# Selection compares on the vector engine, held-back loads, a dense finish by row block, and a row sum moved by the vector engine

### What does this kernel compute?

```python
# attention: q, k, v (2, 8, 576, 64), f (2, 8, 576)
scores = scale * np.matmul(q, k.transpose(0, 1, 3, 2))
log_f = np.log(np.clip(f, 0.0001, 1.0))
cum = np.cumsum(log_f, axis=-1)
scores = np.where(causal, -1e9, scores + cum[:, :, :, None] - cum[:, :, None, :])
attn = np.exp(scores - np.max(scores, axis=-1, keepdims=True))
attn = attn / (np.sum(attn, axis=-1, keepdims=True) + 1e-09)
x = np.matmul(attn, v)                 # then (1152, 512)
# experts: w1 (8, 512, 1024), w2 (8, 1024, 512), capacity 288
logits = x @ w_gate; expert_idx = np.argmax(logits, axis=1)
# disp[e, c]: the c-th token of expert e, in token order, up to the capacity
h = np.maximum(np.einsum('ecd,edf->ecf', disp, w1), 0.0)
y = np.einsum('ecf,efd->ecd', h, w2)
# out[i] = gate_w[i] * y[expert_idx[i], pos[i]] for the tokens kept, else 0
# dense: w_in (512, 2048), w_out (2048, 512)
h = x @ w_in
g = np.where(h >= 1, h, np.where(h <= -1, 0.0, (h + 1) ** 2 / 4))
out = g @ w_out
```

### What was edited?

- GpSimd no longer builds the selection matrices. VectorE does: four ahead of the rest of the routing arithmetic, the others one behind each low part. ScalarE now scales all ten rows to be scattered, five of which were VectorE's.
- At the start, the loads of head pair 1 wait until pair 0 and its decays have landed, V of pair 0 goes behind them, pair 2 and V of pair 1 move further back, and `f` is loaded ahead of K of pair 0. The filler products (`spin`) stay in the first step alone.
- The second head's row sums of the joint tile are moved from partitions 64-127 to 0-63 by VectorE's own instruction; the product with `shift`, and its waits, go.
- In the last column group of the dense block, the two last `hidden` stand together, and the last three products are ordered by row block, so that blocks 0, 1 and 2 end one after the other. ScalarE copies block 1, VectorE blocks 0 and 2.
- Half loads begin two chunks earlier (`LATE` is 4 E + 2), so chunk 4 E + 3 is cut within the dense iterations, and the first gated part no longer waits for it.
- The second cut of chunk 3 in expert 0 goes from `m` = 4 to `m` = 5; the zeroing of `y_t` covers columns 288 to 1151 alone.

```diff
@@ -207,7 +207,7 @@
         NCHUNK = 4 * E + 8
-        LATE = 4 * E + 4
+        LATE = 4 * E + 2
         DENSE_SLOT = [4, 0, 1, 2, 3, 5, 6, 7]
@@ -241,8 +241,7 @@
-            before = 4 * E + 1 if g == LATE else g - 1
-            wait_cut(eng, before, part)
+            wait_cut(eng, g - 1, part)
             src, n, _ = chunk(g)
@@ -351,14 +350,16 @@
             load_pair(0)
+            sp.wait_ge(f0_in, 16)
+            sp.wait_ge(qk_in[0], 112)
             load_pair(1)
             load_v(0)
-            load_pair(2)
             sp.wait_ge(f_steps, 3)
             sp.dma_start(c_dram[:, :], fl[:, 0, :]).then_inc(c_out, 16)
-            load_v(1)
+            load_pair(2)
             sp.wait_ge(c_out, 16)
             load_decay(1)
+            load_v(1)
             load_chunk(sp, 0)
@@ -401,8 +401,6 @@
             step(g.tensor_copy(ident_b[:], ident[:]))
-            step(g.memset(shift[:, D:P], 0.0))
-            step(g.tensor_copy(shift[:, 0:D], ident[:, D:P]))
             step(g.tensor_copy(mask4_b[0:64, :], mask_b[0:64, 0:64]))
@@ -440,27 +438,26 @@
-            pool.wait_ge(places0, 2)
-            for i in range(TILES):
-                g.tensor_scalar(sel[:, i], slot_f[:], small[:, 10, i:i + 1], None, ALU.is_equal).then_inc(sel_sb, 1)
-
             pool.wait_ge(r_dest, 1)
...
             for i in range(TILES):
-                pool.wait_ge(xr_v if i % 2 == 0 else xr_a, i // 2 + 1)
+                pool.wait_ge(xr_a, i + 1)
                 n = QN[i % NT]
...
             pool.wait_ge(x0_ps, KD)
-            g.memset(y_t[:, 1].bitcast(F32), 0.0).then_inc(pads, 1)
+            g.memset(y_t[:, 1, :, CAP:N].bitcast(F32), 0.0).then_inc(pads, 1)
             pool.wait_ge(xt_ps, ST)
             pool.wait_ge(idx_sb, 1)
-            g.memset(y_t[:, 0].bitcast(F32), 0.0).then_inc(pads, 1)
+            g.memset(y_t[:, 0, :, CAP:N].bitcast(F32), 0.0).then_inc(pads, 1)
             for i in range(ST):
-                pool.wait_ge(o_copied, i + 1)
+                if i == 3 * (NC - 1) + 1:
+                    pool.wait_ge(o_copied_a, 1)
+                else:
+                    pool.wait_ge(o_copied, i + 1 if i < ST - 1 else i)
                 g.indirect_dma_start(out=out[:, :], out_offset=bass.IndirectOffsetOnAxis(ap=tok_sorted[:, i:i + 1], axis=0),
@@ -578,9 +575,6 @@
                     pe.wait_ge(consts, 1)
-                if hd == 0:
-                    pe.wait_ge(exped, UNITS * (p + 1))
-                    mm(bank(b, 1, 448), shift[:], rowsum[:, p % 2, 0, LAST:NT], start=True, stop=True).then_inc(sum_ps, 1)
                 pe.wait_ge(o1_sb, 2 * p + hd + 1)
@@ -599,7 +593,7 @@
                 p, t = divmod(n, NT)
-                if n < 3:
+                if n == 0:
                     spin(4, 5)
@@ -667,8 +661,6 @@
             times_v_full_tiles(1, 1)
-            pe.wait_ge(exped, UNITS * PAIRS)
-            mm(bank(2, 1, 448), shift[:], rowsum[:, end % 2, 0, LAST:NT], start=True, stop=True).then_inc(sum_ps, 1)
             for hd in range(2):
@@ -798,36 +790,50 @@
+            def product_block(c, j, m):
+                i = NJ * c + j
+                s = slots[DENSE_SLOT[2 * (j // 4) + 1]]
+                hi, lo = (s[:, r, 512 * (j % 4):512 * (j % 4) + 512] for r in range(2))
+                gh, gl = (g_t[:, i % NG, r, P * m:P * m + P] for r in range(2))
+                b = bank(2 + 3 * (c % 2) + m)
+                mm(b, gh, hi, start=(j == 0), stop=False)
+                mm(b, gh, lo, start=False, stop=False)
+                return mm(b, gl, hi, start=False, stop=(j == NJ - 1))
+
             def product(c, j):
-                i = NJ * c + j
-                pe.wait_ge(d_lo, i + 1)
+                pe.wait_ge(d_lo, NJ * c + j + 1)
                 if c == 0 and j % 4 == 0:
...
                     pe.wait_ge(o_copied, 3 * (c - 1))
-                s = slots[DENSE_SLOT[2 * (j // 4) + 1]]
-                hi, lo = (s[:, r, 512 * (j % 4):512 * (j % 4) + 512] for r in range(2))
                 for m in range(3):
-                    gh, gl = (g_t[:, i % NG, r, P * m:P * m + P] for r in range(2))
-                    b = bank(2 + 3 * (c % 2) + m)
-                    mm(b, gh, hi, start=(j == 0), stop=False)
-                    mm(b, gh, lo, start=False, stop=False)
-                    last = mm(b, gl, hi, start=False, stop=(j == NJ - 1))
+                    last = product_block(c, j, m)
                 last.then_inc(o_used, 1)
-            for i in range(NC * NJ + 2):
-                if i < NC * NJ:
-                    hidden(*divmod(i, NJ))
+            for i in range(NC * NJ - 1):
+                hidden(*divmod(i, NJ))
+                if i == NC * NJ - 2:
+                    hidden(NC - 1, NJ - 1)
                 if i >= 2:
                     product(*divmod(i - 2, NJ))
+            pe.wait_ge(d_lo, NC * NJ - 1)
+            for m in range(2):
+                for j in range(NJ - 3, NJ - 1):
+                    product_block(NC - 1, j, m)
+            pe.wait_ge(d_lo, NC * NJ)
+            for m in range(2):
+                product_block(NC - 1, NJ - 1, m).then_inc(o_ps, 1)
+            for j in range(NJ - 3, NJ):
+                last = product_block(NC - 1, j, 2)
+            last.then_inc(o_ps, 1)
...
             act.dma_start(cb[:, 0, 0:2, :], f[0, 0:2, :].partition_broadcast(P)).then_inc(f0_in, 16)
+            act.dma_start(fl[:, 0, :], f.rearrange("b h s -> (b h) s")).then_inc(f_in, 16)
             load_keys(act, 0)
-            act.dma_start(fl[:, 0, :], f.rearrange("b h s -> (b h) s")).then_inc(f_in, 16)
             act.wait_ge(f0_min, 1)
@@ -894,6 +900,8 @@
+            ROWS_AT = {5: [0, 1], 6: [2, 3], 7: [4], 8: [5], 9: [6, 7, 8, 9]}
+
             def select_hi(i):
@@ -901,7 +909,7 @@
             def scaled_rows(i):
-                if i == 1:
+                if i == 0:
                     act.wait_ge(r_dest, 1)
@@ -910,10 +918,9 @@
                 select_hi(i)
-                if i in (4, 6, 7, 8, 9):
-                    scaled_rows({4: 1, 6: 3, 7: 5, 8: 7, 9: 9}[i])
-            act.wait_ge(xr_v, TILES // 2)
-            act.wait_ge(xr_a, TILES // 2)
+                for r in ROWS_AT.get(i, []):
+                    scaled_rows(r)
+            act.wait_ge(xr_a, TILES)
             for kk in range(KD):
@@ -949,8 +956,8 @@
                     A.activation(hid[:, m, 0], bank(m % 4, CAP), ACT.Relu).then_inc(h_hi, 1)
-                    if e == 0 and m in (2, 4):
-                        cut_hi(3, m // 2 - 1)
+                    if e == 0 and m in (2, 5):
+                        cut_hi(3, m // 5)
                     if e >= 1 and m == Y_AT:
@@ -969,16 +976,21 @@
                     cut_x_hi(e + 1)
-                for g in range(4 * e + 4, 4 * e + 6 if e + 1 < E else 4 * e + 7):
+                for g in range(4 * e + 4, 4 * e + 6):
                     cut_hi(g, 0)
...
-            late = [(g, part) for g in range(4 * E + 4, NCHUNK) for part in range(2)]
+            late = [(g, part) for g in range(LATE, NCHUNK) for part in range(2)]
             act.wait_ge(cols, 1)
-            cut_hi(4 * E + 3, 0)
-            cut_hi(4 * E + 3, 1)
+
+            def gated_hi(i):
+                act.wait_ge(d_sum, i + 1)
+                if i >= NG:
+                    act.wait_ge(o_used, i + 1 - NG)
+                A.activation(g_t[:, i % NG, 0, :], act_g[:, i % 2, :], ACT.Copy).then_inc(d_hi, 1)
+
             for i in range(NC * NJ + 1):
@@ -987,15 +999,17 @@
                     A.activation(act_r[:, i % 2, :], bank(i % 2, TC), ACT.Relu, bias=half[:, 1:2], scale=0.5).then_inc(d_act, 1)
-                if i >= 1:
-                    act.wait_ge(d_sum, i)
-                    if i == 1:
-                        wait_cut(act, 4 * E + 3)
-                    if i > NG:
-                        act.wait_ge(o_used, i - NG)
-                    A.activation(g_t[:, (i - 1) % NG, 0, :], act_g[:, (i - 1) % 2, :], ACT.Copy).then_inc(d_hi, 1)
+                if i == 0:
+                    wait_cut(act, 4 * E + 1)
+                    gated_hi(0)
+                elif i >= 2:
+                    gated_hi(i - 1)
                 if late:
                     cut_hi(*late.pop(0))
+            i = 3 * (NC - 1) + 1
+            act.wait_ge(o_ps, 2)
+            act.wait_ge(o_out[i % 3], 16 * (i // 3))
+            A.activation(o_sb[:, i % 3, :], bank(2 + 3 * ((NC - 1) % 2) + 1), ACT.Copy).then_inc(o_copied_a, 1)
@@ -1055,10 +1069,7 @@
                 dve.wait_ge(r_inv, 3 * p + 1)
-                dve.wait_ge(sum_ps, p + 1)
-                if p < PAIRS - 1:
-                    dve.wait_ge(ox_ps, 2 * p + 1)
-                V.tensor_scalar(rinv[0:64, p % 2, 1, LAST:NT], bank(7 if p < PAIRS - 1 else 2, 1, 448, 64), 1.0e-9, None,
+                V.tensor_scalar(rinv[0:64, p % 2, 1, LAST:NT], rowsum[64:128, p % 2, 0, LAST:NT], 1.0e-9, None,
                                 ALU.add).then_inc(r_inv, 1)
@@ -1158,6 +1169,9 @@
+            def compare(i):
```

(45 more changed lines are left out.)

### What does the profiler show before the change?

How to read it: one execution, slowest core, us unless ns; L and a number is a source line. 1 busy time by engine, 2 the same in 40 slices (tenths; PEclk the granted TensorE clock), 3 DMA queues, 4 the chain that set the end, 5 groups by cost and what they waited for, 6 DMA issues and landing times.

```text
span 581.9 us, 9504 instructions
## 1 busy us (share of the span) xinstructions
PE 559.2 (96%) x3658; PEld 505.5 (87%) x3658; DVE 336.9 (58%) x663; ACT 292.6 (50%) x584; POOL 72.2 (12%) x78
## 2 busy tenths in 40 slices
PE   7999999999899899999999999999999999999993
PEld 3688888877789899999999999989999999999992
DVE  4777777886745565575846557776343534353432
ACT  4677777763534345473644547655333333333330
POOL 8311111103871100000000000000000200020001
PEclk8999999999999899999999999999999999999998
DMA  8888562220167163635456363551000100000001
GB/s 169 220 264 202 158 159 77 83 73 2 74 222 252 27 211 124 217 92 200 151 178 213 110 217 98 193 148 70 0 1 0 55 2 1 1 36 19 0 1 54
DMA packets 51212, 63.63 MB, mean 109 GB/s; under 512 B 30496, under 2 KB 30528, under 8 KB 51168
## 3 DMA queue, kind: packets, MB, share of 16 engines
q1 hardware_dynamic: 48272, 57.34, 31.8%
q0 software_dynamic: 1520, 4.77, 2.3%
q10 hardware_dynamic: 1376, 0.92, 0.6%
HBM read 58.25 MB, written 4.77 MB: 108 GB/s over the span
## 4 chain that ended last, share of the span: by engine, by line
PE 89%; DVE 2%; POOL 2%; issue 2%; ACT 1%; DMA 1%; another core or an unknown queue 1%; SPq 0%; DVEq 0%; ACTq 0%
PE ps L736 11%; PE ps L737 11%; PE ps L738 11%; PE ps L813 6%; PE ps L814 6%; PE ps L815 6%; PE ps L796 5%; PE ps L798 5%; PE ps L797 5%; PE ps L549 4%; PE ps L531 4%; PE ps L574 3%; PE ps L568 3%; POOL sel L445 2%; PE ps L518 2%
## 5 line engine op out<-in xcount | busy, mean ns | idle before, releaser
L285 DVE TENSOR_TENSOR slot<-stage,slot 128x1024 fp32r<-128x1024 f32 x80 | 95.7, 1222 | 20.6 <-ACT slot L278 20.5
L988 ACT ACTIVATE act_t<-ps,half 128x384 f32<-128x384 f32 x48 | 27.9, 582 | 115.3 <-PE ps L798 115.3
L1291 DVE SCALAR_TENSOR_TENSOR act_t<-act_t 128x384 f32<-128x384 f32 x48 | 26.8, 558 | 99.2 <-ACT act_t L988 99.2
L278 ACT ACTIVATE slot<-stage 128x1024 fp32r<-128x1024 f32 x80 | 81.7, 1052 | 4.3 <-DMA stage<-in_moe_w_in_dram 2.6
L736 PE MATMUL ps<-xe,slot 128*128 128x288 f32 x256 | 76.3, 298 | 4.1 <-DVE xe L1234 2.0
L737 PE MATMUL ps<-xe,slot 128*128 128x288 f32 x256 | 76.3, 298 | 0.0
L738 PE MATMUL ps<-xe,slot 128*128 128x288 f32 x256 | 76.0, 297 | 0.0
L736 PE MATMUL ps<-hid,slot 128*128 128x288 f32 x256 | 75.6, 295 | 0.0
L737 PE MATMUL ps<-hid,slot 128*128 128x288 f32 x256 | 75.6, 295 | 0.0
L738 PE MATMUL ps<-hid,slot 128*128 128x288 f32 x256 | 75.3, 294 | 0.0
L951 ACT ACTIVATE hid<-ps 128x288 fp32r<-128x288 f32 x64 | 26.2, 412 | 95.4 <-PE ps L738 87.2
(11 more groups left out here) (175 smaller groups left out, 1110.0 us busy)
## 6 DMA issues: line engine op xcount, KB each, us to landing
stage<-in_moe_w_dram SPq DMA_DIRECT2D x32, 1024.0 KB, 5.2
cb<-c_scratch SPq DMA_DIRECT2D x7, 576.0 KB, 3.7
x_sorted<-x_scratch SPq DMA_DIRECT2D x9, 258.0 KB, 4.8
q_nat<-in_q_dram SPq DMA_DIRECT2D x16, 128.0 KB, 3.1
v_nat<-in_v_dram SPq DMA_DIRECT2D x16, 128.0 KB, 4.1
stage<-in_moe_w_in_dram SPq DMA_DIRECT2D x2, 1024.0 KB, 6.1
stage<-in_moe_w_out_dram SPq DMA_DIRECT2D x2, 1024.0 KB, 5.3
stage<-in_moe_w_in_dram SPq DMA_DIRECT2D x4, 512.0 KB, 4.9
```

The source lines that it names most:

```text
L278: nc.scalar.activation(s[:, 0, at], stages[n_buf][:, at], ACT.Copy).then_inc(w_hi, 1)
L285: nc.vector.tensor_tensor(s[:, 1, at], stages[stage_of(g)[0]][:, at], s[:, 0, at].bitcast(F32), ALU.subtract).then_inc(w_lo, 1)
```

### How long did it take before?

| what | value |
| --- | --- |
| time, median of 3 runs | 582.02 us |
| the profiled execution's own time | 584.01 us |
| its span | 581.9 us |
| PE busy | 559.2 us (96%) |
| DVE / ACT / POOL busy | 336.9 / 292.6 / 72.2 us |
| share of PE in the chain that ended last | 89% |
| `L813` PE product in the dense block, idle time before it in all | 2.0 us, ended by DVE `g_t` |
| PE idle / granted clock, 0 to 10 us | 3.47 us / 0.91 |
| PE idle / granted clock, 10 to 20 us | 0.60 us / 0.92 |
| PE idle / granted clock, 100 to 150 us | 2.76 us / 1.00 |
| PE idle / granted clock, 165 to 175 us | 1.36 us / 1.00 |
| PE idle / granted clock, 190 to 195 us | 1.53 us / 0.76 |

### What was predicted before the run?

TensorE was taken to bound the kernel, so changes count only where it waits and after it is done. 2.9 + 2.0 + 0.5 + 0.7 + 1.2 + 1.0 = 8.3 us saved, hence 573.7 us, range 570.5 to 577.5.

### Did it help?

Faster: a run takes 1.0% less time than it did.

The kernel after takes 577.5 us, median of 4 runs (576.18 to 577.88); the kernel before took 582.02 us beside it, median of 4 (581.68 to 583.2). The ratio is 0.9899, 95% interval 0.987 to 0.9928: 4.5 us less by the medians.

The account below looks back on a forecast made before the run.

Parts of the forecast that it names:

- The end: After TensorE's last product: by row block, two copies and scatters fall under remaining products, saving 2.6 us.
- The further 0.3 us: The wait for the gated part goes too, taking the saving from 2.6 to 2.9 us.
- The selection: Compares moved from GpSimd to VectorE, about 0.27 us each: about 1 us saved, counted as 0.5.
- the luckier case: Gap before the fifth compare: the clock does not fall there, so about 1 us is saved, not half.
- The start: Up to the first scores: with `f` first and fewer loads competing, 2 us gained.
- the way to lose: Pair 1 and V of pair 0 come too late, the clock falls there and in selection; about 584 us, slower 0.03.
- Expert 0: Rows scattered some 6 us earlier may relieve TensorE's 1.36 us wait at 165 to 175: 0.7 us.
- The dense block's beginning: Most of the 2.0 us wait for `g_t` goes: 1.2 us.
- The row sums: In attention, eight small row-sum products of some 0.15 us, and their waits, go: 1 us.

### Why was the prediction right in direction and range, and its gain nearly twice too large?

The forecast was 573.7 us, 8.3 less than before, in a range of 570.5 to 577.5; measured were 577.5, at its upper edge with nothing to spare, 4.5 less. The main cause of the gain is that the last copies and scatters now run beneath TensorE's last products, 2.58 us, with 3.4 us more from shorter waits and fewer products on TensorE's path: four stretches of the trace shrank by 1.33 us (attention), 1.05 (selection), 1.03 (the experts and the dense block's beginning) and 2.58 (the end). That is 6.0 us, where the prediction had 1.0, 0.5, 1.2 and 2.9 for them. The start took back 0.85 to 2.16 us, depending on which of two traces of the kernel before is taken. It had been counted as 2.0 us gained, and that is the main reason why the gain came out at 4.5 us and not at 8.3; 0.7 us counted for expert 0 did not come either.

- **The end: right.** The last scatter was to start one copy and about 0.3 us behind TensorE, saving 2.6 us. From the copy of the last block to the end it went from 8.54 to 5.96 us. With this part alone in the kernel before it took 5.98, and the time fell to 0.995 of before (0.9922 to 0.9979). The further 0.3 us, from the wait for the gated part, did not come: TensorE still waits 0.32 us for it, one product earlier in the stream.
- **The selection: right, the deduction too.** A compare was put at 0.27 us on VectorE and takes 0.30; the last low parts and the routing before them set the pace. About 1 us was to be saved, less half of it if TensorE's clock fell in the gap ahead of the fifth compare, hence 0.5 in the sum. In the trace of the kernel after, the clock stayed full in that gap of 1.73 us and 1.05 us were gained, 15.86 to 14.81. That was the luckier case: of the five traces of kernels with the new selection, three show 14.81 to 14.84 us, and in two the clock fell in the gap and it took 15.72 and 15.81, so nearly all of the gain went.
- **The start: wrong in sign; this is the step that failed.** It said that with `f` first and fewer loads competing, 2 us would be gained; 0.85 to 2.16 us were lost. `f` first did what it should: the copy of Q came 1.42 us earlier. Whether TensorE could use that hung on its clock: eight filler products stand between the transposes and the first scores, and the prediction had not looked at them as work that stands in line. In the traces of before and after, the clock was at half for most of them, and they ended at 13.1 us in both, so next to nothing was gained. In traces with the clock full there, the first scores started at 12.80 in the kernel before, traced again, and at 11.48 in the kernel after with the later fillers put back: 1.3 us gained. Fewer competing loads gave next to nothing: TensorE's first transposes start at 8.45 instead of 8.53. What the hold cost had been named as the way to lose, but not for these loads: pair 1 and V of pair 0 were in time, and the decays, behind seven more issues, were not. They were issued at 20.10 instead of 18.02; TensorE waited 1.51 us instead of 0.34, and its clock then fell to half. With the order of the loads alone put back, the wait was 0.33 us, the clock stayed full there, and the product of 320 columns started at 30.41 instead of 32.74. With the fillers put back alone, the wait was 1.69 us and the clock fell as well. With the decays alone moved ahead of pair 2, the wait came a pair later, at 4.88 us, and the time was 577.45 us, no better.
- **Expert 0: right that a stall was there, wrong that the kernel owned it.** 0.7 us were counted on, for a wait in expert 0 of the trace. In the kernel before, traced again, that stretch took 17.62 us instead of 19.88, and 17.65 after the change. Nothing was gained there. It is part of why the spans differ by 6.1 us and the medians by 4.5.
- **The dense block's beginning: right.** 1.2 us were forecast; the stretch lost 1.03. The wait ahead of the first product of 1.7 us is gone, 0.36 us of wait came ahead of the second.
- **The row sums: right in size.** 1.0 us was forecast; attention's stretch lost 1.33. The removed product took about 0.14 us of TensorE's stream (37.29 to 37.43 us in the trace of before), eight of them 1.1 us. This part was not run alone, so it is argued and not shown; and attention's stretch by itself varies by more, from 110.14 to 113.33 us in three traces of kernels with the same attention, when the clock falls near its end. The 1.33 us are read from three traces in which it did not fall there.

What stays open: how much of a run's time the hold costs. The kernel with the order of loads put back was faster than the kernel after by 1.5 us in the medians (576.0 and 577.5, on different chips), with ratios to before of 0.9894 (0.9854 to 0.9934) and 0.9899 (0.987 to 0.9928). Two more pairs, each on one chip, differ by as much the same way, though the fillers differ in them too: 577.36 (loads held) and 576.0, 577.45 (loads held) and 576.31. The traces show the wait and its remedy; the times do not resolve it. Open, too, is what makes the clock fall near the end of attention, where TensorE had no gap: those falls cost one execution 1.3 to 3.2 us and are as large as most of the parts of this change.

### What carries over to other kernels?

Before an earlier input is counted as a gain, read what stands between it and its use in the same engine's program: fillers that keep the clock up are work in line, and they may end later than the input comes, the more so when the clock is at half. A hold on one load shifts every load behind it in its queue, so follow the queue to the transfer with the least slack, several stages on, and not only the loads that are held. At the end of a kernel, the order of the last products by output block is worth the copies and scatters that then run beneath TensorE, 2.6 us here, and it can be read off one timeline. A gain of 1 us that opens a gap on TensorE should be looked at in several traces, with the granted clock beside it, before it is counted.

### What did the runs show of the hardware that was not expected?

- **A stall of one execution.** In one trace two copies on ScalarE came 1.8 and 5.2 us late, with the releaser given as "issue" and "remote", and TensorE lost 2.2 us; no other of the eight traces has it. A wait without a named releaser should be seen in a second trace before it is explained.
- **Half-speed stretches come and go.** The same wait of 2.0 us ahead of expert 1 was followed by a fall to half speed in the kernel after, and not in the kernel with the loads put back: from the first sorted copy to the dense block's fifth activation it took 210.20 and 208.66 us, so such a stretch cost 1.54 us there. Near the end of attention the clock fell in four of the eight traces, between 135 and 138 us, though TensorE's row shows it busy without a break for the 2 us before; this cost 1.30 us in the kernel after with the loads as before (110.12 us for the stretch instead of 108.82) and 3.18 us in the kernel before with the new finish (113.33 instead of 110.15). In seven of the eight traces the clock was at half for some time in the first 20 us, in one (with the fillers put back) it was not, and the eight fillers took 1.89 us there, 2.71 in the kernel after. The page "TensorE: Matmul & The Clock Gate" of the Trainium skill, in its Part 1, says that the same kernel shows different numbers of products at the low clock from run to run. Two traces of the kernel before agree: the clock was at half from about 8 to 12 us in one, from about 14 to 17 us in the other.
- **A gap that fillers had covered can bring the clock down.** Where TensorE had been idle for 1.49 us ahead of the first scores, without fillers, the clock was at half from about 11 to 18 us. In the kernel after with the later fillers put back, eight fillers stood there and left no gap, and the clock was full until 28 us; in the kernel before, traced again, the fillers ended early, a gap of 1.39 us was left, and the clock was at half from about 14 to 17 us.
- **A gap of one length is not always followed by a fall.** Ahead of the fifth compare TensorE stood 1.73 us in the kernel after and 2.21 and 2.22 in two others, and the clock stayed full; it stood 1.74 and 2.21 us in another two, and the clock fell to half.
- **Small transfers land late right behind large ones.** The decays of a pair (one transfer of 576 KB and two of 144 KB) took 3.3 to 5.1 us to land when issued at 17 to 20 us, and 8.1 to 11.1 us when issued from 27 to 33 us, right behind two 1 MB chunks (medians in each of the eight traces). The Trainium skill ("Trainium Kernel Development and Optimization", Key Constraints) says that transfers of all issuing engines run on the same 16 DMA engines and interleave. All these transfers were issued by one engine, so no run here shows that for several.
